# The first feed-forward's up-projection by Strassen blocks: seven block products for a pair of tiles

### What does this kernel compute?

```python
xt = x.transpose(0, 2, 1)
h = xt @ U @ V                                   # U: 768 x 32, V: 32 x 768
u = x + h.transpose(0, 2, 1)
ch = np.maximum(u @ w_ch1, 0.0) @ w_ch2          # w_ch1: 512 x 2048, w_ch2: 2048 x 512
x = (u + ch).astype(np.float32)
# second feed-forward: relu(x @ w_in), a convolution of 3 taps over positions, gate, @ w_out
```

### What does the change do?

Two tiles of the first feed-forward become a pair. The pair's product is 2 x 2 blocks: 256 inputs by 128 channels for the weights, 256 inputs by 384 positions for the activations. The first pair of each batch is computed as before (`plain`); the other seven of each batch take seven block products in place of eight (Winograd's form), each of 6 matmuls, with the sums of weight blocks (`sum_A`, VectorE) made for each pair and those of activation blocks (`join_x`, `sum_T`, `high_T`, `low_T`) once for each batch. Products are collected in banks 6 and 7; ScalarE takes three intermediate results out (`keep`) and VectorE adds them to what lies in bank 7 (`join`). One row of the down tiles stands between two products. The loops of this stage are unrolled. The weights' loads, copies and splits go by pairs.

The queue that loads (SyncE):

```diff
+            def load_pair(q):
+                if q == 1:
+                    sp.wait_ge(qk_split, NH - 1)
+                elif q:
+                    sp.wait_ge(wA_lo_done, nth_A(q - 1, 0))
+                for t in range(2):
+                    dst = raw_A(q, t).rearrange("p a c n -> p (a c) n")
+                    sp.dma_start(dst, w1_tiles[2 * (q % PAIRS) + t]).then_inc(rawA_loaded[q % 2], 16)
+            def load_B(d):
+                if d >= 2:
+                    sp.wait_ge(wB_lo_done, d - 1)
...
+            load_pair(0)
+            load_B(0)
+            load_B(1)
+            for q in range(1, NQ):
+                load_pair(q)
+                load_B(2 * q)
+                load_B(2 * q + 1)
```

GpSimd:

```diff
+            for q in range(1, NQ):
+                few = q + 1 == NQ or plain(q + 1)
+                low_B(2 * q - 1)
+                prepare(q + 1, range(1 if few else 3))
+                low_B(2 * q)
+                prepare(q + 1, range(1, 2) if few else range(3, 6))
+                if 1 <= q <= KT:
+                    join_x(1, q - 1)
+                if PAIRS + 1 <= q <= PAIRS + 4:
+                    for j in (2 * (q - PAIRS - 1), 2 * (q - PAIRS - 1) + 1):
...
```

ScalarE:

```diff
+            def high_A(q, k):
+                act.wait_ge(rawA_loaded[q % 2], 32 * (q // 2 + 1))
...
+                    if first in SUM_OF and k != 4:
+                        act.wait_ge(A_summed, 4 * (q - plain_before(q)) + SUM_OF[first] + 1)
...
+                nc.scalar.copy(A_blocks(0, first, n), src).then_inc(wA_hi_done, 1)
+            def keep(q, k):
+                act.wait_ge(product, nth_product(q, (1, 3, 5)[k]))
+                nc.scalar.copy(kept[k], bank(6, HALF)).then_inc(product_kept, 1)
...
+            tile(0, 1)
+            prepare(1, range(1))
+            high_T(0, 0)
+            high_T(0, 1)
+            high_T(0, 2)
+            prepare(1, range(1, 3))
...
+                    keep(q, 0)
+                    high_B(2 * q - 1)
+                    prepare(q + 1, range(1))
+                    high_joined(q, 0)
+                    keep(q, 1)
+                    if not few:
+                        prepare(q + 1, range(1, 3))
+                    keep(q, 2)
+                    high_B(2 * q)
+                    high_joined(q, 1)
+                    if not few:
+                        prepare(q + 1, range(3, 4))
+                    high_left(q)
+                    if few:
+                        prepare(q + 1, range(1, 2))
+                    else:
+                        prepare(q + 1, range(4, 6))
+                    high_joined(q, 2)
```

VectorE, the order within a Strassen pair:

```diff
+                    join(q, 0)
+                    if not few:
+                        sum_A(q + 1)
+                    low_joined(q, 0)
+                    if q == PAIRS - 2:
+                        sum_T(1)
+                    join(q, 1)
+                    low_joined(q, 1)
+                    low_left(q)
+                    join(q, 2)
+                    low_joined(q, 2)
```

TensorE:

```diff
+            def multiply(q, k):
+                b = q // PAIRS
+                first, operand, at, begins, after = (
+                    (0, lambda low: act_block(low, b, 0, 0), 6, True, ()),
+                    (1, lambda low: act_block(low, b, 1, 0), 7, True, ()),
+                    (S2, lambda low: T_block(low, 1, 1), 6, False, ((product_kept, 1),)),
+                    (S1, lambda low: T_block(low, 0, 0), 7, True, ((block_joined, 1),)),
+                    (S3, lambda low: T_block(low, 0, 1), 6, False, ((product_kept, 2),)),
+                    (A22, lambda low: T_block(low, 1, 0), 6, False, ((product_kept, 3),)),
+                    (S4, lambda low: act_block(low, b, 1, 1), 7, False, ((block_joined, 2),)))[k]
+                pe.wait_ge(wA_lo_done, nth_A(q, (1, 1, 2, 3, 4, 5, 6)[k]))
...
+                for c in range(2):
+                    for i, (wl, al) in enumerate(((0, 0), (0, 1), (1, 0))):
+                        last = nc.tensor.matmul(bank(at, HALF), A_blocks(wl, first)[:, c, :], operand(al)[:, c, :],
...
+                last.then_inc(product, 1)
...
+                ahead = 1 if plain(q - 1) and q > 1 else 0
+                for k in range(7):
+                    multiply(q, k)
+                    if k >= ahead:
+                        downs(q - 1, k - ahead, 1)
+                downs(q - 1, 7 - ahead, 1 + ahead)
```

More of the change, by code:

```diff
@@ L146, in build, with flat, raw_A, A_blocks @@
         wB_lo = [m[:, 0:DM] for m in k_B_full]
-        hid_hi, hid_lo = q_A, k_A
+        hid_hi, hid_lo = [*q_A, *qk_hi], [*k_A, *qk_lo]
+        def flat(ap):
+            return ap.rearrange("p a n -> p (a n)")
+        def raw_A(q, t):
+            return (qk_raw[t][:, 0:KT * P] if q % 2 else flat(rawA[t][:])).rearrange("p (a c n) -> p a c n", a=2, n=P)
+        block_sums = [m.rearrange("p (c n) -> p c n", n=P) for m in (
+            qk_raw[0][:, KT * P:S], qk_raw[1][:, KT * P:S], flat(v_raw[0][:])[:, 0:2 * P],
+            flat(v_raw[1][:])[:, 0:2 * P])]
+        def A_blocks(low, first, n=1):
+            pairs, more = (wA_lo, v_parts[1]) if low else (wA_hi, v_parts[0])
+            flat_part = flat(pairs[first // 2][:]) if first < 4 else more[:].rearrange("p t a d -> p (t a d)")
+            at = (first % 2 if first < 4 else first - 4) * 2 * P
+            return flat_part[:, at:at + n * 2 * P].rearrange("p (c n) -> p c n", n=P)
+        x_whole = [x_flat[:, i * KT * S:(i + 1) * KT * S].rearrange("p (c n) -> p c n", c=KT) for i in range(2)]
+        def X_block(b, i, j):
+            return x_whole[b][:, 2 * i:2 * i + 2, j * HALF:(j + 1) * HALF]
+        def T_block(low, i, j):
+            return flat((probs_T_lo if low else probs_T_hi)[i][:]).rearrange("p (c n) -> p c n", c=2)[
+                :, :, j * HALF:(j + 1) * HALF]
+        def act_block(low, b, i, j):
+            return (act_lo if low else act_hi)[:, b, 2 * i:2 * i + 2, j * HALF:(j + 1) * HALF]
         conv_sb = [sb(f"conv_sb{i}", [P, TAPS]) for i in range(2)]
@@ L153, in build @@
         gated = qk_scaled
+        kept = [gate[:, 0:HALF], gate[:, HALF:S], conv_all[:, 0:HALF]]
+        joined = [conv_all[:, HALF:S], gated[:, 0:HALF], gated[:, HALF:S]]
         const_mem = sem("const_mem")
@@ L276, in build, with plain, plain_before, nth_product @@
         HALVES = (slice(0, HALF), slice(HALF, S))
[L278 to L288, removed]
+        PAIRS = FF1 // 2
+        NQ = B * PAIRS
+        assert PAIRS % 2 == 0 and KT == 4
+        def plain(q):
+            return q % PAIRS == 0
+        def plain_before(q):
+            return -(-q // PAIRS)
+        def nth_product(q, k):
+            return 7 * (q - plain_before(q)) + k
+        def nth_joined(q, k):
+            return 3 * (q - plain_before(q)) + k
+        def nth_A(q, k):
+            return 2 * plain_before(q) + 6 * (q - plain_before(q)) + k
+        def nth_A2(n):
+            return nth_A(NQ, n)
+        def nth_up(e):
+            return 2 * plain_before(NQ) + e - BASE if e >= BASE else 2 * plain_before(e // 2) + e % 2
+        def order(q):
+            return (0, 1) if plain(q) else (1, 0)
+        def down_tile(d):
+            q = d // 2
+            return q, order(q)[d % 2]
+        A1, A21, A22, S1, S2, S3, S4 = 0, 2, 3, 4, 5, 2, 6
+        PREPARED = ((A1, 2), (S2, 1), (S1, 1), (S3, 1), (A22, 1), (S4, 1))
+        SUM_OF = {S1: 0, S2: 1, S3: 2, S4: 3}
+        T_ORDER = ((0, 0), (0, 1), (1, 1), (1, 0))
+        def A_source(q, k):
+            first, n = PREPARED[k]
+            if first == A1:
+                return raw_A(q, 0)[:].rearrange("p a c n -> p (a c) n")
+            if k == 4:
+                return raw_A(q, 1)[:, 1, :, :]
+            return block_sums[SUM_OF[first]]
         @block.sync
@@ L378, in store @@
                     sp.dma_start(out[b, i * P:(i + 1) * P, :], out_sb[:, i, :]).then_inc(stored, 16)
[L380 to L385, removed]
+            load_pair(0)
[5 more added lines that the diff above has]
+                load_B(2 * q + 1)
             for n in range(N2):
[L387 to L390, removed]
+                load_A(n)
+                load_taps(n)
+                load_B(BASE + n)
                 if FF2 + 4 <= n < FF2 + 4 + NT // 2:
@@ L517, in low_total, with prepare @@
                                    ALU.subtract).then_inc(total_lo, 1)
[L519 to L525, removed]
-                    else:
[L527 to L541, removed]
+            def prepare(q, ks):
+                for k in ks:
+                    if q == NQ:
+                        low_A2(k)
+                    else:
+                        low_A(q, k)
+            prepare(0, range(2))
+            low_B(0)
+            for j in range(KT):
+                join_x(0, j)
+            prepare(1, range(6))
+            for q in range(1, NQ):
[8 more added lines that the diff above has]
+                    for j in (2 * (q - PAIRS - 1), 2 * (q - PAIRS - 1) + 1):
+                        if j < KT:
```

(187 more changed lines are left out.)

251 lines of the change are left out of this document (128 added, 123 removed).

### What did one profiled run look like?

How to read it: one execution, slowest core, us unless ns; L and a number is a source line. 1 busy time by engine, 2 the same in 40 slices (tenths; PEclk the granted TensorE clock), 3 DMA queues, 4 the chain that set the end, 5 groups by cost and what they waited for, 6 DMA issues and landing times. The chain is left out here.

```text
span 695.1 us, 13000 instructions
## 1 busy us (share of the span) xinstructions
PE 678.0 (98%) x4292; PEld 630.6 (91%) x4292; DVE 368.1 (53%) x729; ACT 359.1 (52%) x730; POOL 220.2 (32%) x232
## 2 busy tenths in 40 slices
PE   4999999999999999999999999999999999999998
PEld 3899999999999999999999999999999988999986
DVE  4688888888888886611111113111111178867565
ACT  3788787878788786422222222322222256656554
POOL 6544554554444301132222333772222200000000
PEclk9999999999999999999999999999999999999999
DMA  7654444445553320022121212212222203212422
GB/s 195 164 142 128 115 115 118 120 118 156 132 144 97 79 72 17 1 62 89 60 60 60 60 60 62 61 60 60 66 68 77 61 31 92 61 62 62 121 77 91
DMA packets 36545, 60.46 MB, mean 87 GB/s; under 512 B 8032, under 2 KB 14400, under 8 KB 36512
## 3 DMA queue, kind: packets, MB, share of 16 engines
q1 hardware_dynamic: 36512, 60.04, 31.2%
HBM read 36.53 MB, written 4.62 MB: 59 GB/s over the span
## 5 line engine op out<-in xcount | busy, mean ns | idle before, releaser
L978 DVE SCALAR_TENSOR_TENSOR k_A<-psum,q_A 128x768 fp32r<-128x768 f32 x31 | 29.7, 958 | 217.7 <-ACT q_A L688 217.7
L1196 PE MATMUL psum<-act_hi,wA_hi 128*128 128x384 f32 x384 | 128.6, 335 | 0.3 <-ACT h_pad L698 0.3
L1196 PE MATMUL psum<-act_hi,wA_lo 128*128 128x384 f32 x384 | 128.5, 335 | 0.0
L1196 PE MATMUL psum<-act_lo,wA_hi 128*128 128x384 f32 x384 | 128.4, 334 | 0.0
L688 ACT ACTIVATE q_A<-psum 128x768 fp32r<-128x768 f32 x31 | 25.2, 812 | 189.7 <-PE psum L1196 189.7
L850 DVE TENSOR_REDUCE neg_max<-psum 128x1 f32<-128x768 f32 x96 | 91.6, 955 | 35.1 <-PE psum L1134 34.2
L496 POOL TENSOR_TENSOR wA_lo<-rawA,wA_hi 128x512 fp32r<-128x512 f32 x34 | 44.4, 1307 | 206.6 <-ACT wA_hi L621 206.6
L861 DVE TENSOR_TENSOR probs_T_lo<-psum,probs_T_hi 128x384 fp32r<-128x384 f32 x192 | 101.3, 545 | 2.8 <-ACT probs_T_hi L582 2.8
L572 ACT ACTIVATE probs<-psum,neg_max 128x768 f32<-128x768 f32 x96 | 87.8, 914 | 1.0 <-DVE neg_max L850 0.8
L1235 PE MATMUL psum<-k_A,q_B 128*128 128x512 f32 (+1 forms) x256 | 86.8, 339 | 0.0
L1235 PE MATMUL psum<-q_A,q_B 128*128 128x512 f32 (+1 forms) x256 | 86.3, 337 | 0.0
(11 more groups left out here) (121 smaller groups left out, 1296.0 us busy)
## 6 DMA issues: line engine op xcount, KB each, us to landing
rawA<-in_moe_w_ch SPq DMA_DIRECT2D x32, 256.0 KB, 2.8
rawB<-in_moe_w_ch SPq DMA_DIRECT2D x32, 256.0 KB, 2.7
k_A<-qk_hi SPq DMA_DIRECT2D x32, 192.0 KB, 4.1
rawA<-in_moe_w_in SPq DMA_DIRECT2D x16, 256.0 KB, 2.9
rawB<-in_moe_w_out SPq DMA_DIRECT2D x16, 256.0 KB, 2.7
qk_raw<-in_q SPq DMA_DIRECT2D x16, 192.0 KB, 3.3
qk_raw<-in_k SPq DMA_DIRECT2D x16, 192.0 KB, 3.4
v_raw<-in_v SPq DMA_DIRECT2D x16, 192.0 KB, 2.4
```

Of the source, the lines that this page charges most:

```text
L978: nc.vector.scalar_tensor_tensor(halves(hid_lo[par][:]), hidden, 0.0, halves(hid_hi[par][:].bitcast(F32)), ALU.max, ALU.subtract).then_inc ...
L1196: last = nc.tensor.matmul(o, w[par][:, c, :], a[:, b, c, cols], start=(c == 0 and i == 0), stop=(c == KT - 1 and i == 2))
```

### What were the times without the change?

| | before |
|---|---|
| median of 3 runs | 697.23 us |
| profiled execution, its own time | 696.93 us |
| its span | 695.1 us |
| TensorE matmuls busy | 678.0 us (98%), 4292 instructions |
| VectorE busy | 368.1 us (53%) |
| ScalarE busy | 359.1 us (52%) |
| GpSimd busy | 220.2 us (32%) |
| up matmuls (one line for both feed-forwards) | 3 groups of 384, 128.6 + 128.5 + 128.4 us |
| granted TensorE clock | 1.00 |

### What was predicted before the run?

TensorE was taken to bound the first feed-forward. From 697.2 us, less 14.6 saved, plus 18 of pair waits and 4.5 for the start and GpSimd's sums, it predicted 705 us, range 690 to 714.

### Faster or slower?

Change in run time: +5.5%.

The changed kernel takes 735.42 us (median of 4 runs, 731.46 to 739.35) against 697.28 us for the kernel before (median of 4): the ratio is 1.0548, with a 95% interval of 1.0489 to 1.0608. The profiled execution took 731.46 us with a span of 729.6 us, and a mean granted TensorE clock of 0.981 where it was 1.00.

What follows compares the result with a forecast made beforehand.

Steps and rivals of the forecast that it cites:

- the late loads: First feed-forward, Strassen pairs: next pair's weight loads queue behind a load waiting for GpSimd's split; 18 us of wait in all.
- 1 to 2 us for GpSimd's sums: First feed-forward: sums on GpSimd delay its split, adding 1 to 2 us.
- The saving of 14.6 us: First feed-forward on TensorE: 42 up matmuls instead of 48 in each of 14 Strassen pairs save 14.6 us.
- The mechanism: Strassen pairs: late loads hold ScalarE's weight copy, then the third product's removal from its bank, which the fifth product needs.
- The size of the wait, 1.3 us for each pair: Before each Strassen pair's fifth product: ready at 8.4 us, let go at 9.3 to 10.1; 1.3 us taken, 18 in all.
- The start, 3 us: Second pair's first weights are copied and split only behind the first pair's last relu: about 3 us, once.
- The way to 688 us: Loads land early or ScalarE catches up, so only the start's wait offsets the saving; faster by over 0.2% had chance 0.24.

### Why was the prediction right in kind and wrong in size?

The prediction was slower, 705 us in a range of 690 to 714. It was slower, at 735.4 us. The main cause is the one it named, the late loads. With nothing changed but the loads' place in the queue, the kernel takes 697.3 us: late loads cost 38 us, not the 18 us that the prediction gave them. It had added up a saving of 14.6 us, 18 us of wait (1.3 us in each of 14 pairs), 3 us at the start and 1 to 2 us for GpSimd's sums.

- **The saving of 14.6 us** (six matmuls of 0.174 us less in each of 14 pairs). Right: with early loads, a pair takes 15.75 us, against 16.8 us for an ordinary one by the distances of the matmuls before. In the changed kernel it hardly shows in the busy time, 676.4 against 678.0 us, because matmuls behind gaps run longer.
- **The mechanism** (the next pair's load behind GpSimd's split, behind ScalarE's copy; ScalarE waits for the landing before it frees the bank of the third product). Right at every link. Moving the loads up took the wait away, and so did letting ScalarE free the bank first while the loads stayed late, in the pairs that had no other work: 15.75 us again, and 718.8 us for the kernel.
- **The size of the wait, 1.3 us for each pair.** This is the step that failed. It was priced from a pair with nothing else in it and multiplied by 14. Such pairs agree: from the fifth product of one to that of the next the trace has 17.0 us, 1.25 over 15.75. But few pairs are like that. From fifth product to fifth product the twelve intervals within a batch (the bar stands between the batches) take

```text
17.2 17.0 17.0 18.2 18.8 20.7 | 18.0 18.0 19.8 18.0 18.7 16.0 us
```

  or 217.3 us together. With the loads early the same twelve take 191.1 us (ten of 15.75, one of 16.65, and the first behind the bar, which holds one row more, 16.87): 26.3 us less, where 12 x 1.3 would be 15.6. In the second batch GpSimd adds up the totals of the first (3.97 us for two of them) between its split of one weight and that of the next. The prediction gave these sums 1 to 2 us for the whole kernel; they come before the queue's load, so that they add to the same chain. Late in the first batch two weight loads took 4.63 and 5.24 us in the chain instead of 3.5. And the end of the second batch waits for its last weights in the same way: 2.8 us before the first tile of the second feed-forward. Outside the twelve intervals the late loads cost 7.4 us more, so that the two profiled executions lie 33.7 us apart. That of the changed kernel was the fastest of its four runs (731.5 to 739.4 us); the medians lie 38.1 us apart, and the other 4 us are not traced.
- **The clock.** The prediction had no term for it. Behind some of these gaps the granted clock falls to the lower of TensorE's two levels, 1.2 of 2.4 GHz. Behind a gap of 1.99 us a row and a product that take 1.05 us each took 1.75 and 1.89 us, and behind one of 2.75 us the first tile of the second feed-forward took 5.97 instead of 4.2 us.
- **The start, 3 us.** Also too small. The trace shows 11.1 us, and the products and rows behind them at the lower clock took 2.26, 1.92 and 1.74 us instead of 1.05. The prediction saw the copy and split of the weights behind the last relu. It missed that this split stands behind GpSimd's joins (it ended at 304.08 us, 3.95 us before the product), and that VectorE frees the banks for the first product only behind its sums of weight and of activation blocks (at 307.89 us). Beside GpSimd's work a weight sum takes 1.4 to 2.1 us where one that began with GpSimd idle took 0.4 us, and the first activation sum 2.52 us where the last took 0.97. With the start put in another order on top of the early loads, the kernel took 688.1 instead of 697.3 us: 9.2 us.
- **The way to 688 us**, if no pair waits. The pairs' waits did go with the early loads, and the kernel took 697.3 us, because the start cost more than 3 us: its gap of 11.1 us, the three slow pieces behind it (5.98 us instead of 3.15) and 1.8 us of short waits elsewhere are 15.7 us, and 697.3 us is 15.2 us above what the saving alone would give. The prediction's own terms would give 685.6 us here (697.2 - 14.6 + 3), not 688.

The loads' place and the start's order, 38.1 and 9.2 us, lead from the changed kernel's 735.4 us to 688.1 us. The saving of 14.6 us alone would put the kernel at about 682 us. What is left, 6 us, is a gap of 2.2 us at the start, the lower clock behind it, waits of 1.1, 0.7 and 0.3 us elsewhere, and a part that was not resolved.

### What carries over to other kernels?

Before matmuls are taken out of a kernel that TensorE bounds, follow the loads through the in-order queues: one load that waits for a split holds up those behind it, and a copy that waits for a landing holds up those that free a bank. Price such a chain in the pair with the most other work on it, not in the emptiest, and allow for the lower clock behind gaps of 2 us and more. Put loads that wait for nothing ahead of those that wait: here a few lines of reordering were worth 38 us, and with a reordered start they turned a kernel that was 5.5% slower into one that is 1.2% faster than the one before.

### What did the runs show of the hardware?

**VectorE beside GpSimd.** Sums of 256 columns whose inputs both lie in SBUF took 0.41 us where they began with GpSimd idle and 1.41 to 2.07 us where it was at work. The changed kernel's groups by line on VectorE, 291 to 306 us (count, then busy us and mean ns):

```profile
L1208 DVE TENSOR_TENSOR v_raw<-qk_raw 128x256 f32<-128x256 f32 x1 | 2.1, 2067 | 0.0
...
L1267 DVE TENSOR_TENSOR act_lo<-psum,act_hi 128x768 fp32r<-128x768 f32 x2 | 1.8, 943 | 0.0
L1206 DVE TENSOR_TENSOR qk_raw<-qk_raw 128x256 f32<-128x256 f32 x1 | 1.4, 1405 | 0.0
...
L1204 DVE TENSOR_TENSOR qk_raw<-qk_raw 128x256 f32<-128x256 f32 x1 | 0.4, 415 | 0.0
```

The subtraction that reads one input from PSUM kept its 0.94 us beside the same GpSimd work. The Trainium skill says in "SBUF — State Buffer", section "SBUF: two separate sides", that VectorE with two SBUF inputs and GpSimd take one port pair in turn, for a whole instruction each. The trace agrees: the sum of 1.41 us ran beside a GpSimd instruction of 1.49 us, the next two beside joins of 1.9 us each (7.69 us for four). With the joins moved into the mix, a conversion of 64 columns with one SBUF input took 1.51 instead of 0.20 us beside them; why this one waits was not tried.

**The clock behind short gaps.** In the kernel with early loads and a reordered start, TensorE had been busy without a break for 20 us; behind a gap of 2.21 us the first matmul took 0.66 us, and the granted clock was 0.83 over the 10 us that hold the gap. In the changed kernel the clock was 0.66 over 5 us behind a gap of 1.99 us, at 500 us. Gaps of 2.16 us at 390 us and of 2.26 us at 520 us had no such mark: the next products took 1.28 and 1.30 us, like those behind gaps of 1.0 us. So gaps of about 2 us came out both ways.
